# Attention, a dense MLP and a routed MLP on one core: moved turns, splits and tables, and more constant products

## The diff under test

Six things change, and nothing of what is computed.

1. Opening: 4, 1 and 0 constant products instead of 2, 2 and 1 before, between and behind pair 0's turns. Pair 1's pieces 0 and 1 are both turned in block 1, and piece 2 alone in block 2.
2. SyncE issues the four ring loads earlier: behind pair 6's value loads, ahead of its wait for pair 5's results and of pair 7's value loads.
3. `tables()` leaves pair 6's last block and comes behind chunk 13 (`FC - 3`) of MLP group 0; its scratch is now `x2T`. The four weight splits of VectorE go one to a block, from pair 6's last block on, instead of two, one, one in pair 7.
4. Half of `up_ahead(1)` stands ahead of the last `values`, half behind it.
5. The routing of the last group gets 40 constant products (`keep_warm`: 4, 2, 5, 18, 7 and 4), which multiply two weight tiles into a PSUM bank that nobody reads.
6. VectorE makes `src_i`, `dst_f` and `dst_i` right behind `hi_gate`, ahead of the experts' order and the table of tiles.

```diff
@@ -303,7 +303,7 @@
 
         def turns(first):
 
-            return ((), (0,), (1, 2)) if first else ((0,), (1, 2), ())
+            return ((), (0, 1), (2,)) if first else ((0,), (1, 2), ())
 
         def over_pairs(eng, body):
 
@@ -376,6 +376,15 @@
 
             load_qk(1)
             load_v(0)
+            def load_ring(j):
+
+                if j >= RING:
+                    sp.wait_ge(*low_part(j - RING))
+                f0 = order0[j // 2] * P
+                src = (w_out[f0:f0 + P].rearrange("p (c f) -> p c f", c=DC) if j % 2 else
+                       w_in.rearrange("(c p) f -> p c f", p=P)[:, :, f0:f0 + P])
+                sp.dma_start(ring[:, j % RING].rearrange("p (c f) -> p c f", c=DC), src).then_inc(ring_in[j % RING], 16)
+
             with sp.If(windowed(sp) == 1):
                 sp.wait_ge(turned_in, 3)
                 load_qk(2)
@@ -384,6 +393,9 @@
                     if n + 3 < NP:
                         sp.wait_ge(turned_in, 3 * n + 6)
                         load_qk(n + 3)
+                    if n == NP - 3:
+                        for j in range(RING):
+                            load_ring(j)
                     sp.wait_ge(pv_ready, BLOCKS * n + BLOCKS)
                     load_v(n + 2)
                     if n == 2:
@@ -398,14 +410,11 @@
                         heads = a.rearrange("b (n i) (t p) d -> (b n) i p t d", i=2, p=P)
                         for i in range(2):
                             sp.dma_start(dst[:, :, i], heads[bass.ds(n, 1), i].squeeze(0)).then_inc(qkv_loaded, 16)
-            for j in range(2 * FC):
-
-                if j >= RING:
-                    sp.wait_ge(*low_part(j - RING))
-                f0 = order0[j // 2] * P
-                src = (w_out[f0:f0 + P].rearrange("p (c f) -> p c f", c=DC) if j % 2 else
-                       w_in.rearrange("(c p) f -> p c f", p=P)[:, :, f0:f0 + P])
-                sp.dma_start(ring[:, j % RING].rearrange("p (c f) -> p c f", c=DC), src).then_inc(ring_in[j % RING], 16)
+                for j in range(RING):
+                    load_ring(j)
+            for j in range(RING, 2 * FC):
+                load_ring(j)
+
             def load_expert(o, e):
                 for kc in range(KC):
 
@@ -797,8 +806,9 @@
                 link(ts(mod_n[:], mod_f[:], -1.0, 1.0, ALU.mult, ALU.add))
                 row = lambda m: mbias[:, m:m + 1].broadcast_to([P, NT, E])
                 link(tt(mb_tok[:], mod_f[:].unsqueeze(2).broadcast_to([P, NT, E]), row(1), ALU.mult))
-                link(tt(tmp_e[:], mod_n[:].unsqueeze(2).broadcast_to([P, NT, E]), row(0), ALU.mult))
-                link(tt(mb_tok[:], mb_tok[:], tmp_e[:], ALU.add))
+                spare = x2T[:, 0, 0:NT * E].rearrange("p (t e) -> p t e", e=E)
+                link(tt(spare, mod_n[:].unsqueeze(2).broadcast_to([P, NT, E]), row(0), ALU.mult))
+                link(tt(mb_tok[:], mb_tok[:], spare, ALU.add))
 
             flat = lambda x: x.rearrange("p a w -> p (a w)")[:, 0:WIN + P]
             link(ts(flat(w_t[:]), flat(jposw[:]), ng, MASKED, ALU.is_ge, ALU.mult))
@@ -879,10 +889,9 @@
                         if b >= 2:
                             normalise(b - 2, bp)
                         if n == NP - 2 and u == 2:
-                            tables()
+                            split_ahead(0)
                         if last:
-                            for i in ((0, 1), (2,), (3,))[u]:
-                                split_ahead(i)
+                            split_ahead(u + 1)
                         if not last:
                             for k_ in turns(first)[u]:
                                 turned_qk(3 * n + 3 + k_, k_, 1 - par, (par + 1 + k_) % 2)
@@ -946,6 +954,8 @@
                 for j in range(AHEAD if first else 0, FC):
                     hidden(g * FC + j, order0[j] if first else j, banks[j % 2][:, 0:GW],
                            h_act[:, j % 2], h_h[:, j % 2], h_l[:, j % 2])
+                    if first and j == FC - 3:
+                        tables()
                     if not first:
                         if j == 8:
                             choose(g - 1)
@@ -954,8 +964,9 @@
                         if j == 13:
                             gates(g - 1)
                 if first:
-                    dve.memset(credit[:, 15:16], 0.0).then_inc(dve_step, ROUTE + 3 * AHEAD)
-                    count[0] += ROUTE + 3 * AHEAD
+                    rest = start + per_group - count[0]
+                    dve.memset(credit[:, 15:16], 0.0).then_inc(dve_step, rest)
+                    count[0] += rest
                 assert count[0] == start + per_group, (count[0] - start, per_group)
 
             tiles_of = lambda x, g: x[:, bass.ds(g * GT, GT)]
@@ -1039,6 +1050,12 @@
             tt(hi_gate[:], hi_hot[:], gate[:].unsqueeze(2).broadcast_to([P, NT, NW]), ALU.mult
                ).then_inc(hi_ready, 1)
 
+            dve.wait_ge(slots_ready, 1)
+            slot = lambda m: wide[1][:, 512 + m * NW:512 + (m + 1) * NW]
+            dve.tensor_copy(src_i[:], slot(1)).then_inc(sources_ready, 1)
+            link(ts(dst_f[:], slot(0), -2.0 * N, 2.0 * N, ALU.mult, ALU.add))
+            tt(dst_i[:], dst_f[:], slot(1), ALU.add).then_inc(tables_ready, 1)
+
             link(tt(used_id[:], used, iota_e[:], ALU.mult))
             link(tt(tmp_o[:], order[:, 0:E].unsqueeze(1).broadcast_to([P, E, E]),
                     iota_e[:].unsqueeze(2).broadcast_to([P, E, E]), ALU.is_equal))
@@ -1054,11 +1071,6 @@
             tt(new_i[:, 0:NS], te_f[:, 1:NW], te_f[:, 0:NS], ALU.subtract)
             dve.tensor_copy(te_i[:], te_f[:]).then_inc(tiles_known, 1)
 
-            dve.wait_ge(slots_ready, 1)
-            slot = lambda m: wide[1][:, 512 + m * NW:512 + (m + 1) * NW]
-            dve.tensor_copy(src_i[:], slot(1)).then_inc(sources_ready, 1)
-            link(ts(dst_f[:], slot(0), -2.0 * N, 2.0 * N, ALU.mult, ALU.add))
-            tt(dst_i[:], dst_f[:], slot(1), ALU.add).then_inc(tables_ready, 1)
             dve.wait_ge(slots_ready, 2)
             dve.tensor_copy(slot_gate[:], wide[0][:, 0:NW]).then_inc(tables_ready, 1)
 
@@ -1120,25 +1132,27 @@
                 for _ in range(n):
                     pe.matmul(wide[1][:, 0:512], warm[:, 0:P], warm[:], start=True, stop=True)
 
-            keep_busy(2)
+            keep_busy(4)
             def thrice(acc, lhs, rhs, start, stop):
 
                 pe.matmul(acc, lhs[0], rhs[0], start=start, stop=False)
                 pe.matmul(acc, lhs[0], rhs[1], start=False, stop=False)
                 return pe.matmul(acc, lhs[1], rhs[0], start=False, stop=stop)
 
-            def up(g, j, w, acc, first=False):
-                if first:
-                    pe.wait_ge(*low_part(2 * j))
-                pe.wait_ge(hT_ready, g * FC + j + 1)
-                for c in range(DC):
+            def up(g, j, w, acc, first=False, cs=range(DC)):
+                if 0 in cs:
+                    if first:
+                        pe.wait_ge(*low_part(2 * j))
+                    pe.wait_ge(hT_ready, g * FC + j + 1)
+                for c in cs:
                     last = thrice(acc[:, 0:GW], [mlp_w(w, m)[:, c * P:(c + 1) * P] for m in (0, 1)],
                                   [x_hl[:, bass.ds(g // GPB * 2 * DC + m * DC + c, 1), bass.ds(g % GPB * GW, GW)
                                         ].squeeze(1) for m in range(2)], c == 0, c == DC - 1)
-                last.then_inc(h_ready, 1)
-
-            def up_ahead(p):
-                up(0, p, order0[p], wide[2][:, p * 512:p * 512 + 512], first=True)
+                if DC - 1 in cs:
+                    last.then_inc(h_ready, 1)
+
+            def up_ahead(p, cs=range(DC)):
+                up(0, p, order0[p], wide[2][:, p * 512:p * 512 + 512], first=True, cs=cs)
 
             def turn_in(f, tiles, fpar):
 
@@ -1153,11 +1167,10 @@
             ready = qk_tiles(0)
             pe.wait_ge(first_in, 64)
             turn_in(0, ready[0:2] + ready[QT:QT + 2], 0)
-            keep_busy(2)
+            keep_busy(1)
             pe.wait_ge(qk_in[0], 64)
             turn_in(1, ready[2:QT], 1)
             turn_in(2, ready[QT + 2:2 * QT], 0)
-            keep_busy(1)
             with pe.If(windowed(pe) == 1):
                 def scores(u, par):
                     for a, t in enumerate(TILES(u)):
@@ -1217,8 +1230,9 @@
                 up_ahead(0)
                 values(END - 2, BLOCKS - 2, (END - 2) % 2, 1)
                 turn_p(END - 1, BLOCKS - 1, (END - 1) % 2)
+                up_ahead(1, range(DC // 2))
                 values(END - 1, BLOCKS - 1, (END - 1) % 2, 1)
-                up_ahead(1)
+                up_ahead(1, range(DC // 2, DC))
             with pe.Else():
                 with pe.Fori(0, B * HP) as n:
                     pe.wait_ge(qkv_loaded, 96 * n + 96)
@@ -1305,13 +1319,21 @@
             group(0, first=True)
             with pe.Fori(1, NG) as g:
                 group(g)
+            def keep_warm(n):
```

(8 more changed lines are left out.)

## What the kernel has to compute

```python
def _attn_ref(q, k, v, n_global, n_local):      # 2 x 8 heads, 768 positions, head size 64
    scores = scale * np.matmul(q, k.transpose(0, 1, 3, 2))
    keep = is_global | is_local                  # first 8 keys, and the last 96 before a query
    scores = np.where(keep, scores - slopes * dist, -1000000000.0)
    a = softmax(scores)                          # written out in the reference
    return np.matmul(a, v)

x = attn_out.transpose(0, 2, 1, 3).reshape(1536, 512)
h = x @ w_in                                     # 512 x 2048
x2 = (np.maximum(h, 0) + alpha * np.minimum(h, 0)) @ w_out
logits = x2 @ w_gate + modality_bias[modality_id]        # 8 experts
e_idx = np.argmax(logits, axis=1); gate_w = softmax(logits)[arange(N), e_idx]
for e in range(8):                               # w1[e]: 512 x 1024, w2[e]: 1024 x 512
    out[e_idx == e] = gate_w * (np.maximum(x2[e_idx == e] @ w1[e], 0) @ w2[e])
```

## Where the time went without the edit

| | |
|---|---|
| runs | 641.3, 636.62, 638.14 us; median 638.14 us |
| profiled execution | 639.88 us, of which the profile's span is 638.1 us |
| mean granted TensorE clock | 0.971 |
| busy share of the span | PE 94%, PEld 78%, DVE 51%, ACT 30%, POOL 23% |
| chain that ended last | PE 80%, DVE 9%, issue 4%, ACT 2%, DMA 2%, POOL 1% |
| DMA | 48.09 MB, mean 75 GB/s |

### Its profile

How to read it: one execution, slowest core, us unless ns; L and a number is a source line. 1 busy time by engine, 2 the same in 40 slices (tenths; PEclk the granted TensorE clock), 3 DMA queues, 4 the chain that set the end, 5 groups by cost and what they waited for, 6 DMA issues and landing times.

```text
span 638.1 us, 10874 instructions
## 1 busy us (share of the span) xinstructions
PE 597.8 (94%) x3338; PEld 499.3 (78%) x3339; DVE 328.1 (51%) x796; ACT 188.9 (30%) x437; POOL 144.2 (23%) x209
## 2 busy tenths in 40 slices
PE   7899998899999999999999989758999999999994
PEld 3677776789989998899989879656777777777773
DVE  3777889587454554545544784355322228722211
ACT  2888887342010000000010220206122137521121
POOL 5254453897000000000000660010111111111110
PEclk9999999999999999999999989758999999999998
DMA  7776642363010000900010000119511107211110
GB/s 158 140 155 111 134 116 85 110 190 100 2 49 1 1 2 0 312 0 0 0 49 0 0 1 0 49 32 367 194 49 39 43 33 238 79 45 38 33 49 13
DMA packets 76587, 48.09 MB, mean 75 GB/s; under 512 B 54799, under 2 KB 62991, under 8 KB 76560
## 3 DMA queue, kind: packets, MB, share of 16 engines
q1 hardware_dynamic: 72336, 40.03, 22.8%
q0 software_dynamic: 2480, 7.34, 3.4%
q10 hardware_dynamic: 1744, 0.39, 0.3%
HBM read 41.46 MB, written 7.08 MB: 76 GB/s over the span
## 4 chain that ended last, share of the span: by engine, by line
PE 80%; DVE 9%; issue 4%; ACT 2%; DMA 2%; POOL 1%; DVEq 1%; SPq 0%; ACTq 0%; POOLq 0%
PE wide L1126 12%; PE wide L1128 11%; PE wide L1127 11%; PE bank L1126 10%; PE bank L1128 10%; PE bank L1127 10%; PE wide L1114 8%; PE bank L1187 3%; PE wide L1167 3%; PE wide L1288 2%; DVE h_l L827 2%; DVE h_act L824 1%; DVE h_h L826 1%; DMA stage<-in_moe_w 1%; DVE t_sc L873 1%
## 5 line engine op out<-in xcount | busy, mean ns | idle before, releaser
L824 DVE TENSOR_SCALAR h_act<-bank,alpha_sb 128x384 f32<-128x384 f32 x62 | 38.3, 617 | 112.2 <-PE bank L1128 112.2
L1126 PE MATMUL bank<-x_hl,wts 128*128 (+1 forms) x248 | 85.6, 345 | 0.0
L1128 PE MATMUL bank<-x_hl,wts 128*128 (+1 forms) x248 | 83.7, 337 | 0.0
L1127 PE MATMUL bank<-x_hl,wts 128*128 (+1 forms) x248 | 83.6, 337 | 0.0
L1126 PE MATMUL wide<-wts,h_h 128*128 128x512 f32 x192 | 76.4, 398 | 6.0 <-DVE h_l L827 5.4
L1128 PE MATMUL wide<-wts,h_l 128*128 128x512 f32 x192 | 76.3, 397 | 0.0
L1127 PE MATMUL wide<-wts,h_h 128*128 128x512 f32 x192 | 76.0, 396 | 0.0
L723 POOL TENSOR_TENSOR wts<-stage,wts 128x1024 fp32r<-128x1024 f32 x8 | 20.0, 2526 | 204.3 <-ACT wts L553 204.3
L1126 PE MATMUL wide<-wts,hg_h 128*128 x120 | 51.4, 428 | 6.0 <-DVE hg_l L1084 6.0
L1084 DVE TENSOR_TENSOR hg_l<-wide,hg_h 128x512 fp32r<-128x512 f32 x30 | 20.7, 691 | 65.5 <-ACT hg_h L580 49.0
L827 DVE TENSOR_TENSOR h_l<-h_act,h_h 128x384 fp32r<-128x384 f32 x64 | 51.7, 808 | 2.2
(11 more groups left out here) (200 smaller groups left out, 1031.1 us busy)
## 6 DMA issues: line engine op xcount, KB each, us to landing
stage<-in_moe_w SPq DMA_DIRECT2D x32, 512.0 KB, 6.9
ring<-in_moe_w_in SPq DMA_DIRECT2D x16, 256.0 KB, 2.8
ring<-in_moe_w_out SPq DMA_DIRECT2D x16, 256.0 KB, 2.9
v_raw<-in_v SPq DMA_DIRECT2D x16, 192.0 KB, 3.0
x_scratch<-x2row SPq DMA_DIRECT2D x4, 768.0 KB, 3.6
k_raw<-in_k SPq DMA_DIRECT2D x14, 192.0 KB, 3.4
q_raw<-in_q SPq DMA_DIRECT2D x14, 192.0 KB, 4.0
v_win<-in_v SPq DMA_DIRECT2D x16, 120.0 KB, 2.9
```

Of the source, the lines that this page charges most:

```text
L824: link(ts(h, acc, 0.0, alpha_sb[:, j:j + 1], ALU.min, ALU.mult))
L1126: pe.matmul(acc, lhs[0], rhs[0], start=start, stop=False)
L1127: pe.matmul(acc, lhs[0], rhs[1], start=False, stop=False)
L1128: return pe.matmul(acc, lhs[1], rhs[0], start=False, stop=stop)
```

## Timing with the edit

Change in run time: -1.1%.

| | median | runs |
|---|---|---|
| before | 637.72 us | 5 (636.22 to 641.3) |
| after | 631.3 us | 5 (629.87 to 632.81) |

The ratio is 0.9892, with a 95% interval of 0.9865 to 0.9919: 6.4 us less. The profiled execution of after took 631.3 us (span 629.5), that of before 639.88 us (span 638.1), so the two traces differ by 8.6 us. 2.2 us of that are the execution: the one profiled of before lies that far above the median of its runs.

What follows compares the result with a forecast made beforehand. TensorE, busy for 94% of the span, was taken as the bound, leaving its gaps and slow-clock stretches. 1.9 + 1.7 + 1.8 + 5.1 - 1.5 = 9.0 us off the median 638.14 us gave 629.1 us, range 625 to 633.5.

Steps and rivals of the forecast that it cites:

- the forecast's own case: Whole kernel: all terms together give 629.1 us for the median, range 627 to 631, chance 0.48.
- the clock falls at 407 us all the same: Rival, last group's routing: clock falls despite the constant products, routing gains 0.4 us in all; 632.3 us, chance 0.18.
- Opening, 1.9 us: Start to first scores: four constant products without pause bring the scores earlier; gain 1.9 us, bounds 0.5 and 2.2.
- the 0.8 us between the last turn's end and the scores: Opening: this 0.8 us was kept when placing the scores at 11.0 us, or 12.4 us at half clock.
- Pair 1's turns, 1.7 us: Before pair 1's scores: piece 1 turned a block earlier, TensorE itself the bound; gain 1.7 us, bounds 1.0 and 1.9.
- End of attention, 1.8 us: End of attention into MLP: moved tables and splits and halved `up_ahead(1)` gain 1.8 us, bounds 0.8 and 3.2.
- `hidden_ahead(1)` escapes them (1.6 us saved): MLP start: chunk 1's `hidden` escapes GpSimd's weight splits, 1.6 us saved; its down product some 3.2 us earlier.
- 1.4 us given back: MLP start: the next chunk's `hidden` falls under GpSimd's splits; TensorE gives back up to 1.6 us, estimated 1.4.
- Routing, 5.1 - 1.5 = 3.6 us: Last group's routing: gather starts 5.1 us earlier, less 1.5 us lost to the clock in tile 0; net 3.6 us.
- 5 fit the 1.3 us of `choose`, 18 the 5.3 us of VectorE, if the clock is full: Routing: at full clock 5 constant products (1.1 us) and 18 (4.0 us) fit into TensorE's waits for VectorE.
- Fall in tile 0, 1.5 us: Tile 0 behind the gather: 4 us of waits let the clock fall; 1.5 us lost, bounds 0 and 1.9.
- Moved at no cost: Tables behind chunk 13 of group 0 just fit (2.15 us); earlier ring loads and `dst_f`, `dst_i` cost nothing.

Runs made afterwards that it cites:

- old_open: Changed kernel with the opening's constant products at 2, 2 and 1 and pair 1's turns in blocks 1 and 2 as before; 634.91 us, ratio 0.9935.
- whole_up: Changed kernel with the second chunk's up products whole behind the last value products; 632.87 us, ratio 0.989.
- old_turns: Changed kernel with pair 1's turns back in blocks 1 and 2 as (0,) and (1, 2), the opening's four constant products kept; 631.77 us, ratio 0.9875.
- no_warm: Changed kernel without the 40 constant products of the routing; 633.0 us, ratio 0.9902.
- fewer: Changed kernel with 3 constant products for 5 ahead of the counting and 12 for 18 ahead of the slot tables; 629.53 us, ratio 0.9853.
- late_src: Changed kernel with src_i, dst_f and dst_i behind the experts' order again, as before; 632.59 us, ratio 0.9896.
- old_end: Changed kernel with the end of attention as before: tables in pair 6, old splits, second chunk's up products in one piece; 632.83 us, ratio 0.9901.
- dense: Changed kernel with eleven more constant products among the last group's logits, then 3 for 5 and 12 for 18; 632.28 us, ratio 0.9882.
- after_again: The changed kernel, unedited, measured and profiled once more; 631.27 us, ratio 0.9879.

## Looking back

### Why the prediction was right, point by point

The forecast was 629.1 us in 625 to 633.5, faster by over 1% at 0.75; 631.3 us and 1.1% came. Two of the four terms were near, one was too small and one too large, and part of the hit is luck: the sum of 9.0 us met the traces' 8.6 because the opening's 0.6 us too little stood against the routing's 1.2 too much, and between the medians only 6.4 us came. 631.3 us lies just outside the forecast's own case (627 to 631) and nearer to the rival "the clock falls at 407 us all the same" (632.3 us, chance 0.18), whose mechanism the routing showed.

- **Opening, 1.9 us: 2.5 by the trace, above the upper bound of 2.2.** The clock rose, the first turns were 0.8 us late at no cost, the queries landed at 9.2 us as worked out. The step that failed is "the 0.8 us between the last turn's end and the scores": one constant product stood there, and the change had moved it. The price depends on when the clock rises without the change: against the old opening in *old_open*, where it rose early, the change is worth 0.7 us, so 2.5 isn't the edit's worth alone.
- **Pair 1's turns, 1.7 us: 1.9**, the upper bound: from the first scores to pair 1 it is 10.92 us with the old turns and 9.00 with the new, to 0.01 us in all fourteen traces. TensorE itself was the bound, as worked out, and ScalarE took nothing.
- **End of attention, 1.8 us: 1.7 to 1.9, by other parts than forecast.** The half of `up_ahead(1)` gave 0.9 to 1.0 (*whole_up*; 0.9 forecast), the tables and splits 1.0 (94.33 less 93.34; 1.0 forecast). "`hidden_ahead(1)` escapes them (1.6 us saved)" holds on VectorE, but the down product of chunk 1 came 1.9 us earlier and not 3.2, because chunk 0's down product, at 109.65 us, had a wait of its own that I hadn't looked for: it began only 0.5 us sooner behind pair 1 than in before, while the up products ahead of it ended 1.7 us sooner. The "1.4 us given back" came to 0.5 and -0.1 us in the two executions; in *whole_up*, *old_open* and *old_turns* it was 1.0, 1.0 and 0.9 (chunk 1 to chunk 2: 7.77, 7.78, 7.65 us against 6.77 in before).
- **Routing, 5.1 - 1.5 = 3.6 us: 2.4 us** (the last three stretches, 237.2 and 234.8 us). The gather came 2.8 us sooner behind group 3, not 5.1. The step that failed is "5 fit the 1.3 us of `choose`, 18 the 5.3 us of VectorE, if the clock is full": it wasn't, 5 took 2.16 us and 18 took 5.71. That is the rival "falls at 407 us all the same", only that the logits had passed before the fall (403 us, 8.1 us behind group 3's last down product, where before had 5.9). These 1.7 us of the logits, and 0.3 of `src_i`, came without any constant product too: in *no_warm* the gather is already 2.1 of the 2.8 us sooner. Why the fall came later behind group 3, no run shows, so 1.7 of the 2.8 us have no shown cause. Where it was full throughout (*whole_up*), the stretch shrank by 4.2 us, so the 5.1 was also summed too high: logits 1.7 (2.2 forecast), counting 0.9 (1.1), slot table 1.2 (1.3), `src_i` 0.3 (0.5). *fewer* reached the same 17.97 us with the clock at 0.50 for 3.4 us of VectorE's work behind the counting.
- **Fall in tile 0, 1.5 us: none.** From 428 to 432 us TensorE was busy for 1.38 of 4 us, and the clock stayed. The row from which the fall was forecast, 373 to 375 us, is the wait in group 3 that is described under the ledger: the same wait went both ways, so a chance for the fall was in the rows of before, but not its certainty. In *old_turns*, *old_open* and *late_src* the clock did fall, 0.5 to 3.1 us ahead of tile 0's down products, and their last stretch is 1.2, 0.2 and 0.5 us longer than after's; in the other nine traces with the change it was 1.00 there. And a slow clock ahead of tile 0's down products costs nothing: in *no_warm* it was 0.50 up to 426 us, and the way from gather to down product was 16.99 us, since the expert's weights end it.
- **Moved at no cost**: right for the tables behind chunk 13, to some 0.3 us: from chunk 2's down product to the product behind the wait in group 3 it is 249.98 us in before and 250.28 and 250.31 in the two traces of after, with no change of the clock in between. (The ledger's 282.80 against 282.95 and 282.41 us can't be compared as they stand, since only before has the fall in group 3.) For the earlier ring loads and `dst_f` no mark shows a cost, and no run undid them alone.

The three medians of before in the later comparisons (638.71, 639.87, 639.47 us) lie above the 638.14 us from which I took the sum off; by the ratios after gained 1.1 to 1.2%, 6.9 to 7.7 us.

What stays open: why the clock falls 5.9, 7.6 to 8.8, 10.5 to 12.5 or 19.1 to 19.3 us behind the same down product in kernels that differ far away or in a few products. Two executions of one kernel agree on it within 0.1 us (before and after), single or many wide products among the logits don't decide it, and a fall shortly before goes with a late one (*old_end*, *whole_up*) but not always (*old_turns*, *dense*, before). The Trainium skill, "TensorE: Matmul & The Clock Gate", part 1, says that the moment at which activity releases the clock differs from run to run. The opening agrees: behind the same eight records the first turns began at 7.72 us in after and at 7.33 in after_again. The two traces of before are closer (7.78 us and 3.41 for four records against 7.74 and 3.28).
